# Routed-expert stage: expert 0 always first, its weights loaded earlier, control flags read at other places

### What does this kernel compute?

```python
# retention attention, B=4, H=8, S=768, D=64
state = gamma * state + k[t] v[t]^T ;  y[t] = scale * q[t] @ state
x = y.transpose(0, 2, 1, 3).reshape(3072, 512)
# routed experts: E = 8, w1 [8, 512, 1024], w2 [8, 1024, 512]
logits = x @ w_gate + modality_bias[modality_id]     # 2 modalities, bias is randn * 0.5
e_idx = argmax(logits, axis=1);  gate_w = softmax(logits)[e_idx]
for e in range(8):
    mask = e_idx == e
    if not mask.any(): continue
    out[mask] = gate_w[mask] * (relu(x[mask] @ w1[e]) @ w2[e])
# bilinear block
y = ((out @ wa) * (out @ wb) @ w3) @ w_out
```

### What was edited?

Expert 0 is given at least one tile, so that it always has a window and always makes the first run, even where no token chose it. Its w1 and w2 are loaded once the last unit's rows are kept; before, w1 waited also for the run table and w2 for the scatter and the window table. The scratch memory of the table's computation is moved away from those weights. The conversion of w1 in the `w3_product` stage goes from one step (f = 6) to four (f = 3 to 6). In each window ACT and DVE read the flag of a new run after the first relu, that of the window to come after the sixth, and the number of the run inside the branch; ACT reads the start row ahead of the last eviction. In the last window, ACT's conversions for the bilinear block are split in two parts, of which the second comes after the first eviction of `outward`.

```diff
-        r = region(at_r + 28 * KB)
+        r = region(at_s + 16 * KB)
         w_sc = r("w_sc", [1, 6, NW + 1, E])
...
-        def runs_of(eng, w):
-            return [(table(eng, n, NEW, 0, 1), table(eng, n, RUN_OF, 0, E - 1)) for n in (w, w + 1)]
-        def if_new(eng, entry, body):
-            new, run = entry
+        def is_new(eng, w):
+            return table(eng, w, NEW_RUN, 0, 1)
+        def if_new(eng, new, w, body):
             with eng.If(new > 0):
-                body(run)
+                body(table(eng, w, RUN_OF, 0, E - 1))
...
         def early_chunks(f):
-            return range(KD) if f == KF - 2 else ()
+            return (f - 3,) if 3 <= f < 3 + KD else ()
...
-            sp.wait_ge(s_run, 1)
-            expert = run_expert(0)
             sp.wait_ge(s_lg, NT)
             sp.wait_ge(s_keep, NT)
-            w1_load(expert)
+            w1_load(0)
+            w2_load(0)
             sp.wait_ge(s_scat, 16 * NT)
             sp.wait_ge(s_xfill, 16)
             sp.dma_start(xin[:, :, :], rows_of(x_sorted, 0)).then_inc(s_x0, 16)
+            sp.dma_start(meta_in[:, :, :], ...).then_inc(s_metal, 16)
             sp.wait_ge(s_tab, 1)
-            w2_load(expert)
-            sp.dma_start(meta_in[:, :, :], ...).then_inc(s_metal, 16)
...
             def window(w, total):                      # ACT
-                this, coming = runs_of(act, w)
                 for f in range(KF):
                     h_hi(w, f)
+                    if f == 0:
+                        this = is_new(act, w)
                     if f in (1, 3):
-                        if_new(act, this, lambda run: w2_hi(run, range(f - 1, f + 1)))
-                if_new(act, coming, w1_hi)
+                        if_new(act, this, w, lambda run: w2_hi(run, range(f - 1, f + 1)))
+                    if f == KF - 3:
+                        coming = is_new(act, w + 1)
+                if_new(act, coming, w + 1, w1_hi)
                 with act.If(total < w + 2):
-                    bilinear_inputs()                  # wab_hi(0..3), yT_hi(0, 0..3)
+                    for j in range(KD):
+                        yT_hi(0, j)
+                    wab_hi(0)
+                    wab_hi(1)
                 for d in range(KD):
+                    if d == KD - 1:
+                        start = start_row(act, w)
                     y_copy(w, d)
                     if d < KD // 2:
                         with act.If(total > w + 1):
                             x_hi(w + 1, range(2 * d, 2 * d + 2))
-                y_store(w)
+                    if d == 0:
+                        with act.If(total < w + 2):
+                            wab_hi(2)
+                            wab_hi(3)
+                y_store(w, start)
...
             whole_tiles(row(TILES), row(COUNT), P)
+            link(ts(e_sc[:, TILES, 0:1], e_sc[:, TILES, 0:1], 1.0, None, ALU.max))
             whole_tiles(row(WINS), row(TILES), GT)
...
             def bilinear_inputs():                     # DVE
+                for j in range(KD):
+                    yT_lo(0, j)
                 for f in range(HF):
                     wab_lo(f)
-                for j in range(KD):
-                    yT_lo(0, j)
```

More of the change, by code:

```diff
@@ L233, in build @@
         s_slot = sem("s_slot")
-        s_run = sem("s_run")
         s_tab = sem("s_tab")
@@ L319, in table @@
             return eng.value_load(at.rearrange("p a b -> p (a b)"), min_val=lo, max_val=hi)
-        NEW, RUN_OF, START, SIZE = range(4)
-        def runs_of(eng, w):
-            return [(table(eng, n, NEW, 0, 1), table(eng, n, RUN_OF, 0, E - 1)) for n in (w, w + 1)]
-        def if_new(eng, entry, body):
-            new, run = entry
+        NEW_RUN, RUN_OF, START, SIZE = range(4)
+        def is_new(eng, w):
+            return table(eng, w, NEW_RUN, 0, 1)
+        def if_new(eng, new, w, body):
             with eng.If(new > 0):
-                body(run)
+                body(table(eng, w, RUN_OF, 0, E - 1))
         def start_row(eng, w):
@@ L413, in run_expert, with of_expert @@
                                      min_val=0, max_val=E - 1)
+            def of_expert(weights, expert):
+                return weights[expert:expert + 1, :, :, :] if isinstance(expert, int) else weights[bass.ds(expert, 1), :, :, :]
             def w1_load(expert):
-                sp.dma_start(we1_raw[:, :, :], we1_v[bass.ds(expert, 1), :, :, :].rearrange("e p c f -> (e p) c f")).then_inc(s_w1r, 16)
+                sp.dma_start(we1_raw[:, :, :], of_expert(we1_v, expert).rearrange("e p c f -> (e p) c f")).then_inc(s_w1r, 16)
             def w2_load(expert):
-                sp.dma_start(we2_raw[:, :, :], we2_v[bass.ds(expert, 1), :, :, :].rearrange("e p c f -> (e p) c f")).then_inc(s_w2r, 16)
-            sp.wait_ge(s_run, 1)
-            expert = run_expert(0)
+                sp.dma_start(we2_raw[:, :, :], of_expert(we2_v, expert).rearrange("e p c f -> (e p) c f")).then_inc(s_w2r, 16)
             sp.wait_ge(s_lg, NT)
             sp.wait_ge(s_keep, NT)
-            w1_load(expert)
+            w1_load(0)
+            w2_load(0)
             sp.wait_ge(s_scat, 16 * NT)
@@ L429, in _ @@
             sp.dma_start(xin[:, :, :], rows_of(x_sorted, 0)).then_inc(s_x0, 16)
+            sp.dma_start(meta_in[:, :, :], x_sorted[0:NT * P, DM:XROW].rearrange("(n p) c -> p n c", p=P)).then_inc(s_metal, 16)
             sp.wait_ge(s_tab, 1)
-            w2_load(expert)
-            sp.dma_start(meta_in[:, :, :], x_sorted[0:NT * P, DM:XROW].rearrange("(n p) c -> p n c", p=P)).then_inc(s_metal, 16)
             nrun = sp.value_load(num_tab[0:1, 0:1], min_val=1, max_val=E)
@@ L608, in y_copy, with y_store @@
                 copy(yout[:, d, :], bank[4 + d % 2][:, :]).then_inc(s_y, 1)
-            def y_store(w):
+            def y_store(w, start):
                 act.wait_ge(s_y, w * KD + (KD + 2))
-                act.dma_start(columns_of(yT_sorted, start_row(act, w)), yout[:, :, :]).then_inc(s_yst, 16)
+                act.dma_start(columns_of(yT_sorted, start), yout[:, :, :]).then_inc(s_yst, 16)
             def wab_hi(f):
@@ L623, in yT_hi @@
                 copy(yT[:, HI, j, :], ytile[:, j, :]).then_inc(s_yThi, 1)
-            def bilinear_inputs():
-                for f in range(HF):
-                    wab_hi(f)
-                for j in range(KD):
-                    yT_hi(0, j)
             def window(w, total):
-                this, coming = runs_of(act, w)
                 for f in range(KF):
                     h_hi(w, f)
+                    if f == 0:
+                        this = is_new(act, w)
                     if f in (1, 3):
-                        if_new(act, this, lambda run: w2_hi(run, range(f - 1, f + 1)))
-                if_new(act, coming, w1_hi)
+                        if_new(act, this, w, lambda run: w2_hi(run, range(f - 1, f + 1)))
+                    if f == KF - 3:
+                        coming = is_new(act, w + 1)
+                if_new(act, coming, w + 1, w1_hi)
                 with act.If(total < w + 2):
-                    bilinear_inputs()
+                    for j in range(KD):
+                        yT_hi(0, j)
+                    wab_hi(0)
+                    wab_hi(1)
                 for d in range(KD):
+                    if d == KD - 1:
+                        start = start_row(act, w)
                     y_copy(w, d)
@@ L1056, in _ @@
             link(dve.tensor_copy(run_tab[:, :], run_k[:, :]))
-            dve.sem_inc(s_run, 1)
             n_tab = NW + 1
@@ L1086, in _ @@
             col = lambda a, c: win_tab[:, a:, c:c + 1].rearrange("p a b -> p (a b)")
-            link(ts(win_tab[:, 0:1, NEW:NEW + 1].rearrange("p a b -> p (a b)"), w_k[:, 2, 0:1], 0.0, 1.0, ALU.mult, ALU.add))
-            link(tt(col(1, NEW), w_k[:, 2, 1:], w_k[:, 2, 0:n_tab - 1], ALU.subtract))
+            link(ts(win_tab[:, 0:1, NEW_RUN:NEW_RUN + 1].rearrange("p a b -> p (a b)"), w_k[:, 2, 0:1], 0.0, 1.0, ALU.mult, ALU.add))
+            link(tt(col(1, NEW_RUN), w_k[:, 2, 1:], w_k[:, 2, 0:n_tab - 1], ALU.subtract))
             link(dve.tensor_copy(col(0, RUN_OF), w_k[:, 2, :]))
@@ L1133, in bilinear_inputs @@
             def bilinear_inputs():
+                for j in range(KD):
+                    yT_lo(0, j)
                 for f in range(HF):
                     wab_lo(f)
-                for j in range(KD):
-                    yT_lo(0, j)
             def window(w, total):
-                this, coming = runs_of(dve, w)
                 for f in range(KF):
                     h_lo(w, f)
+                    if f == 0:
+                        this = is_new(dve, w)
                     if f in (1, 3):
-                        if_new(dve, this, lambda run: w2_lo(run, range(f - 1, f + 1)))
-                if_new(dve, coming, w1_lo)
+                        if_new(dve, this, w, lambda run: w2_lo(run, range(f - 1, f + 1)))
+                    if f == KF - 3:
```

(2 more changed lines are left out.)

### What did one profiled run look like?

The page is one execution under the profiler, slowest core; times in us unless marked ns, Lnnn a source line. Parts: engine busy times, 40 slices in busy tenths (PEclk is TensorE's granted clock), DMA queues, the critical chain, the costliest instruction groups (busy, mean ns, idle before and its releaser), DMA issues.

```text
span 930.5 us, 13022 instructions
## 1 busy us (share of the span) xinstructions
PE 869.9 (93%) x5028; PEld 748.6 (80%) x5029; DVE 285.4 (31%) x497; ACT 238.2 (26%) x388; POOL 75.7 (8%) x81
## 2 busy tenths in 40 slices
PE   6999994899889899999997899999999999999996
PEld 5989973678889897878786888888888888888885
DVE  2667673541212143111133343022122121220220
ACT  1223320431222243212133432122122122221220
POOL 2212037000000000000000000100100001001001
PEclk9999997899999999999998999999999999999998
DMA  9978718451120232311131500101001002001001
GB/s 328 308 270 289 230 69 294 137 216 57 46 92 0 90 128 73 115 45 45 45 135 45 181 1 30 61 1 57 34 0 68 23 0 79 11 0 45 1 1 45
DMA packets 42612, 85.93 MB, mean 92 GB/s; under 512 B 7120, under 2 KB 7632, under 8 KB 42576
## 3 DMA queue, kind: packets, MB, share of 16 engines
q1 hardware_dynamic: 30976, 56.13, 17.8%
q0 software_dynamic: 5744, 19.95, 6.1%
q10 hardware_dynamic: 5856, 9.33, 2.8%
HBM read 63.35 MB, written 22.04 MB: 92 GB/s over the span
## 4 chain that ended last, share of the span: by engine, by line
PE 85%; ACTq 4%; another core or an unknown queue 3%; DVE 2%; ACT 2%; issue 2%; DMA 1%; POOL 0%; DVEq 0%
PE bank L366 73%; ACTq L319 3%; PE bank L731 3%; PE pair L715 3%; PE bank L705 2%; PE bank L722 2%; PE pair L795 1%; DMA mbias<-n_moe_modality_bias_dram 1%; PE bank L743 1%; DVE hT L1122 1%; DVE we_p L905 1%; ACT yout L526 1%; ACT hT L602 0%; ACT wab L526 0%
## 5 line engine op out<-in xcount | busy, mean ns | idle before, releaser
L366 PE MATMUL bank<-yT,wab 128*128 128x512 f32 x1152 | 262.2, 389 | 1.7 <-issue 1.7
L366 PEld LDWEIGHTS bank<-yT,wab 128*128 128x128 f32 x1152 | 216.1, 188 | 46.8 <-issue 1.9
L366 PE MATMUL bank<-xT,we_p 128*128 128x512 f32 (+2 forms) x768 | 158.1, 367 | 21.8 <-DVE hT L1122 18.4
L366 PEld LDWEIGHTS bank<-xT,we_p 128*128 128x128 f32 x768 | 138.7, 197 | 40.8 <-DVE hT L1122 21.0
L366 PE MATMUL bank<-hT,we_p 128*128 128x512 f32 (+2 forms) x768 | 153.7, 357 | 1.3 <-ACT yout L526 1.3
L366 PEld LDWEIGHTS bank<-hT,we_p 128*128 128x128 f32 x768 | 132.8, 188 | 15.9 <-ACT yout L526 1.5
L366 PE MATMUL bank<-wc,gT 128*128 128x512 f32 x576 | 131.5, 389 | 0.0
L366 PEld LDWEIGHTS bank<-wc,gT 128*128 128x128 f32 x576 | 108.1, 188 | 22.5
L1158 DVE TENSOR_TENSOR g<-bank,acopy 128x512 f32<-128x512 f32 x48 | 33.2, 692 | 260.2 <-PE bank L366 260.2
L1122 DVE SCALAR_TENSOR_TENSOR hT<-bank,hT 128x512 fp32r<-128x512 f32 x64 | 43.5, 690 | 187.1 <-ACT hT L602 187.1
L602 ACT ACTIVATE hT<-bank 128x512 fp32r<-128x512 f32 x64 | 37.6, 598 | 130.4 <-PE bank L366 108.4
(11 more groups left out here) (127 smaller groups left out, 529.3 us busy)
## 6 DMA issues: line engine op xcount, KB each, us to landing
we_raw<-in_moe_w_dram SPq DMA_DIRECT2D x6, 2048.0 KB, 9.2
yT_sorted<-yout ACTq DMA_DIRECT2D x8, 1024.0 KB, 4.2
xin<-x_sorted POOLq DMA_DIRECT2D x7, 1024.0 KB, 5.5
qkv<-in_q_t_dram SPq DMA_DIRECT2D x24, 256.0 KB, 3.0
qkv<-in_v_dram SPq DMA_DIRECT2D x24, 256.0 KB, 4.7
ytile<-yT_sorted SPq DMA_DIRECT2D x6, 1024.0 KB, 5.0
qkv<-in_k_t_dram SPq DMA_DIRECT2D x23, 256.0 KB, 4.1
qkv<-in_k_dram SPq DMA_DIRECT2D x20, 256.0 KB, 4.8
```

The source lines that it names most:

```text
L366: i = pe.matmul(out_, left(a), right(b), start=(first and n == 0), stop=(last and n == 2), **kw)
```

### How long did it take before?

| | before |
|---|---|
| time, median of 3 (lowest to highest) | 936.06 us (934.94 to 937.29) |
| profiled execution, its span | 932.35 us, 930.5 us |
| PE busy | 869.9 us, 93% of the span |
| DVE busy | 285.4 us, 31% |
| ACT busy | 238.2 us, 26% |
| granted PE clock, mean | 0.978 |
| routed-expert windows (stores of `yT_sorted`) | 8 |

### What did the forecast say?

PE was taken to set the pace in the windows, stopping at the start of each. From 936.06 us, 15 us (windows) and 3 us (ahead of them) were taken off, giving 918 us, with 80% between 910 and 944 us.

### Did it help?

New time over old: 0.9676, so faster.

The kernel after takes 905.89 us (905.47 to 906.46, 4 runs) against 936.43 us (934.94 to 937.29, 4 runs) for the kernel before. That is 30.5 us faster, ratio 0.9676, 95% interval 0.9659 to 0.9693. The two profiled spans, 930.5 and 904.0 us, differ by 26.5 us: the profiled execution of before took 932.35 us, 4 us less than its median, while that of after took 905.92 us, as its median.

A forecast was written before the change was run, and what follows sets the result against it.

The forecast's parts named there:

- the longest stop: Start of the last window: PE's longest wait, 4.6 us, was put down to the conversion of w2 and expected to stay.
- Start of the windows: Eight PE waits for the low part of the relu, 18.4 us together, behind ACT's table reads; 13.8 us should go.
- The eviction in the last window: Last window: PE's 1.3 us wait for an eviction behind the bilinear block's conversions should go once they are split.
- Ahead of the windows: Before the windows: earlier loads may shorten or shift PE's 11.3 us wait for w3T; gain 3 us, between 8 and none.
- loading w2 earlier gives nothing by itself: Weight loads ahead of the windows: no gain from w2's earlier load, as PE shows no wait for it in the first window.
- Expert 0 not in use: Window loop: without tokens for expert 0, one smallest-width window is added, some 24 us, giving 942 us; held slightly under even.

### Why was the prediction wrong?

**In short.** The direction and both places were right, but 18 us were forecast and 30.5 us measured, below the range of 910 to 944 us. The main cause of the outcome is that ACT's reads of the window table no longer stand between its last eviction and the first relu of a window. Moving the reads alone (ACT's and DVE's, the start row too) made the kernel 21.4 us faster, putting only ACT's four reads back cost the changed kernel 15 us, and taking only two of the four out of the kernel before made it 9.5 us faster. What failed was the size: the longest stop was put down to something else, the clock that PE loses after a stop was left out, and the gain ahead of the windows was set too low.

**Start of the windows, forecast 13.8 us: the mechanism was right, the size too small, for two reasons.**

The first is the step "I put the longest wait, 4.6 us, down to the last window's conversion of w2, which stays". That was wrong. It was the same stop as in the other windows, only longer: the last window has at most two tiles, and its first two steps of `hidden` were over 3.03 us after it began, so PE stood 4.56 us while ACT read. After the change this stop is 0.26 us. What the conversion of w2 costs is another wait, 1.52 us before and 2.35 us after; the forecast had counted its 1.52 us among what goes. In its chain after the change stand two of the moved reads, 0.89 and 0.90 us, one behind the first relu and one ahead of that conversion. The chain of waits of before had it plainly: table reads up to 500.2 us, the relu at 500.40, the low part, PE at 501.77. Together the waits for the low part of the relu fell by 15.8 us, not 13.8.

The second is a term that was missing. After some of its stops PE ran at a lower granted clock. In the third and fourth window (2 and 3, counted from 0, of three tiles each) it was 0.89 and 0.88 over 14 us, and the matmuls behind the stop took 1.4 to 1.6 us more. These windows were forecast to gain their stops, 2.8 and 2.9 us, and gained 4.52 and 4.76. In the last window the clock was 0.67 over 8.6 us before and 0.78 over 7.7 us after, 0.9 us less for the same 48 matmuls. Window 1 went the other way: it lost 1.3 us to the clock only after the change. Over all windows the trace shows 21.45 us of gain; 15.8 are waits for the low part of the relu, 1.3 the eviction, some 2.5 the clock, all told, and the 1.8 that are left are about 0.3 us for each of six stops that went.

**The eviction in the last window, forecast 1.3 us: right in the traces.** The wait is gone, and the split shortens the window by 1.5 us both alone and on top of the moved reads. The timed difference of the split alone is 0.5 us, and its interval holds no change at all, so this part isn't shown by time.

**Ahead of the windows, forecast 3 us, between none and 8: right in kind, too small.** With the earlier loads alone (and w1 converted in four steps) the kernel got 5.8 us faster, and the gain is all ahead of the first window. In the four traces with early loads ACT runs one more round of conversions between 147 and 157 us, so that PE has work; in the four with late loads it runs none. Before, w1's 2 MB were issued at 140.35 us, amid the scatter, and after, w1 and w2 at 122 us, ahead of it. That w1's move is what does it is a reading: neither load was moved alone, so that loading w2 earlier gives nothing by itself isn't shown either. Spreading the conversion of w1 gave nothing (with it back in one step the kernel took 906.47 us, and the stage ahead of the first window 56.4 us, as against 56.5). Why ACT stands at all while the scatter runs is open: the traces name only a remote releaser. The program doesn't ask for it, as ACT waits for the scatter only ahead of the last of its eight rounds and stands ahead of the fourth, and between 138 and 167 us the trace of before records no instruction transfer (the four with early loads record one, near ACT's extra round). In all eight traces, with early or late loads, ACT went on for good at 163.2 to 165.4 us, 3.4 to 4.4 us after the last scatter issue; no run removed the scatter.

**Expert 0 not in use, held nearly even at 942 us: it is in use.** There were eight windows and six weight loads before and after, so the extra window never came. That this case fell out the good way was luck, as the forecast held it little better than even. Its price was read wrongly too: the last window was taken to run from 501.77 to 528.08 us, 26.3 us, but 501.77 us is where PE goes on after the stop of 4.56 us. The window runs from 494.18 us to the bilinear block at 529.80 us, 35.62 us, some 28 us without its waits. The range was made wide by this case on the slow side, and left too little room on the fast one, where the clock and the longest stop were missing.

**The parts sum up.** Alone against before they are 0.9763 (reads), 0.9929 (loads) and 0.9993 (split); their product, 0.9687, lies in the interval of the whole change, 0.9659 to 0.9693. The profiled pair shows 26.5 us, 8.5 more than the forecast: 2.0 at the waits for the low part of the relu, 4.3 for the clock and the 0.3 us for each stop, and 2.1 ahead of the windows. The timed runs show 30.5 us, since the one profiled execution of before was 4 us below its median. About 1 us of that is ahead of the windows, where it took 61.45 us and three other kernels with the late loads took 62.5 to 62.9; the rest isn't located. On two other chips the kernel before took 933.5 and 934.8 us at the median, not 936.4.

### What carries over to other kernels?

At each turn of a loop, list what the evicting engine does between the last eviction of one turn and the first of the next, register reads too: four reads took 3.6 us here, while PE had only two short steps in hand. Move such reads to where the engine waits anyway. They aren't free there: the last window's wait behind the conversion of w2, with two moved reads in its chain, grew by 0.8 us. When pricing a stop of PE, look also at the granted clock behind it: in two windows here a stop of 2.8 to 2.9 us cost half as much again, in others nothing, and over all windows the clock and the 0.3 us at each stop added a quarter to the waits. And look at the chain around the longest wait before it is put down to something else than the rest.

### What did the hardware show that was not expected?

- A register read from the table in SBUF took 0.85 to 0.90 us or 0.27 to 0.29 us on ACT. In each group of four behind a store the first two were the slow ones, and where two of the four were taken out, both that were left were slow. So the place in the group decides, and not the entry read; why isn't shown.
- The clock doesn't fall after every stop, nor by its length alone: in one trace a stop of 2.92 us left the next 72 matmuls at 12.77 us, and one of 1.94 us made them 18.21 instead of 16.6 us. The Trainium skill, "TensorE: Matmul & The Clock Gate", Part 1, says that the same kernel starts with a different number of matmuls at the lower clock from run to run, as the monitor behind the clock is free-running; the losses here vary in the same way after stops amid a kernel, and no run here shows the phase itself.
- The scatter of 24 indirect transfers ran from 130 to 161 us. In the kernel before, PE's matmuls had run in one piece of 96 up to 148 us, and then came mostly one at a time, with up to 1.7 us of "issue" between them; ACT stood for 24.3 us. All eight traces show PE slow and ACT standing in this stretch, with longest stops of ACT between 11.1 and 24.4 us.
